# First MoE: the chunks of w1 meet the states two at a time, at the first step of a batch, and one of the two uses banks of that batch's outputs

## The chip, the cores and the metric

One core of a Trainium2 chip runs the kernel in one launch. The metric is device time in microseconds (us) of that core; lower is better. The kernel before was run three times; its median is 1619.7 us.

## The reference, cut to what matters

An attention between tokens and 32 states per batch and head feeds a first mixture of 8 experts (w1 of each 512 x 1024, w2 1024 x 512), and that feeds a second one. The change is in the first mixture, whose reference is

```python
def _moe_ref(x, w_gate, w1, w2):
    ...
    for e in range(E):
        h = np.maximum(x @ w1[e], 0.0)
        ye = h @ w2[e]
        out += P[:, e:e + 1] * ye
```

Here x has 2176 rows: each of the 4 batches has 512 token rows and 32 state rows. They make 17 tiles of 128 rows; the 17th holds the 128 state rows of all batches.

## The kernel before, in words

All factors are split into a high and a low float32r part, and each product is three matmuls: high by high, high by low, low by high. A token row of x is a softmax-weighted sum of states, x = a S. So the kernel never multiplies token rows by w1: it forms the products of the states with w1 once per expert (`states_w1`, L594), stores them in DRAM (`sw_rows`), reads them back as `swraw`, splits them (`swh`, `swl`), and the hidden rows of a batch are a times these products.

**The loop.** Experts 0 to 7, and in each 32 steps (`i`, with `ls = i % 32`): 4 batches of 8 chunks of 128 hidden columns. On TensorE a step is `hidden(i + 1)` (L806, 6 matmuls of 512 columns into bank 0), then whatever is hung into the step, then `output(i)` (L825, 12 matmuls, three into each of banks 4 to 7, which hold the four output tiles of the batch over its 8 steps). Bank 0 is single: ScalarE takes its high part with a ReLU (`high_h`, L1132), VectorE the low part (`low_h`, L1460), and only then may the next `hidden` write it; `output(i)` covers that time. At a batch's last step VectorE adds the four tiles to `acc` (`add_block`, L1475); the first step of the next batch waits for these adds, tile by tile (`acc_done`).

**What is hung into the steps.** While expert e runs, the next expert `ce = e + 1` is prepared: its 8 chunks of w1 (two halves of 512 columns by four chunks of 128 rows) meet the state rows (`rows_w1`, 3 matmuls of 128 rows into bank 1, which gather over the four chunks of a half) and the states (`states_w1`: 3 products, each of them two matmuls that contract over 64 rows, one into bank 2 and one into bank 3). The steps are in `chunk_steps(e)`. After the fourth chunk of a half ScalarE takes the ReLU of bank 1 (`relu_rows`, L1139), and at `turn_steps(e)` TensorE transposes it (`turn`, bank 1). At `states_out_steps(e)` the state rows of expert e meet w2 (`states_out`, also in bank 1), and `add_rows` adds them.

**Around a chunk.** ScalarE copies both banks of products to the ring `swout` (`keep_sw`, L1127), then splits chunk m + 2 (`high_w1(m + 2)`, L1110), and VectorE takes its low part (`low_w1`, L1445). The split copies `w1h` and `w1l` have room for two chunks, the raw ring `w1raw` for three. ScalarE and VectorE work through their instructions in program order, without a scheduler. SyncE's DMA queue, in program order too, has for each chunk of a step: wait for both copies, store them (two DMAs of 256 KB, L360), load w1 chunk m + 3 (256 KB, L344); then the step's loads of `swraw` (L373) and of w2 (L351). Where its waits are met, it runs ahead of the step. In the first expert's steps two chunks share a step twice (steps 25 and 28), one wholly after the other; in experts 1 to 6 of this kernel none do.

In the names below, `chunk_of(m)` gives expert, half and chunk; `m - 2 * CD` is the number of the stored product.

Of the kernel before, what the change touches and what calls it, by code (L numbers as in the profile page):

```python
# [13 lines left out]
def attention_then_two_moes(nc, x, state, w_gate, w1, w2, r_gate, r_out_gate, r_w1, r_w2, out, x2_rows):  # L14
# [36 lines left out]
    def chunk_steps(e):  # L51
        return [24, 25, 25, 26, 28, 28, 29, 30] if e == 0 else [11, 13, 15, 17, 20, 22, 24, 26]

    def turn_steps(e):
        return [27, 31] if e == 0 else [19, 28]
# [5 lines left out]
    def states_out_steps(e):  # L61
        return [23] * 8 if e == 0 else [2, 3, 4, 5, 6, 7, 8, 9]
# [8 lines left out]
    with ctx:  # L71
# [474 lines left out]
        def _(pe):  # L546
# [278 lines left out]
            def output(i):  # L825
# [4 lines left out]
                for j in range(J):  # L830
                    if fc == 0 and i >= CF:
                        pe.wait_ge(acc_done, (i // CF - 1) * J + j + 1)
                    ts = slice(j * P, (j + 1) * P)
                    mm(PS[:, 4 + j, :], hTh[:, i % 2, ts], w2h[:, fc, :], start=(fc == 0), stop=False)  # L834
                    mm(PS[:, 4 + j, :], hTh[:, i % 2, ts], w2l[:, fc, :], start=False, stop=False)  # L835
                    last = mm(PS[:, 4 + j, :], hTl[:, i % 2, ts], w2h[:, fc, :], start=False, stop=(fc == CF - 1))  # L836
                    if fc == CF - 1:
                        last.then_inc(y_tile, 1)
# [4 lines left out]
            def states_out(e, fc):  # L843

                pe.wait_ge(w2_ready, e * CF + fc + 1)
                pe.wait_ge(sT_lo, 2 * e + 2)
                mm(PS[:, 1, :], sTh[:, fc, :], w2h[:, fc, :], start=(fc == 0), stop=False)
# [37 lines left out]
            for i in range(STEPS):  # L885
# [8 lines left out]
                for m in chunks_at(i):  # L894
                    ce, half, c = chunk_of(m)
                    pe.wait_ge(w1_lo, m + 1)
                    if ce:
                        if c == 0 and half == 0:
                            pe.wait_ge(ysum_added, ce)
# [3 lines left out]
                        if m == 4 * CD:  # L903
                            pe.wait_ge(sT_lo, 2)
                            pe.wait_ge(s_relu, 2)
                        pe.wait_ge(sw_out[0], m - 2 * CD)
                        pe.wait_ge(sw_out[1], m - 2 * CD)
                        states_w1(m, 2)
                    else:
# [3 lines left out]
                        rows_w1(m, rows_bank(0, half))  # L913
                k = turn_at(i)
                if k is not None:
                    if k == 0:
                        pe.wait_ge(lg1_max, 1)
                    if k == 1:
                        pe.wait_ge(sT_lo, 1)
                    turn(k)  # L920
# [125 lines left out]
        def _(act):  # L1046
# [225 lines left out]
            for i in range(STEPS):  # L1272
# [7 lines left out]
                for m in chunks_at(i):  # L1280
                    ce, half, c = chunk_of(m)
                    if ce:
                        keep_sw(m - 2 * CD, 0, 2)
                        keep_sw(m - 2 * CD, 1, 3)
# [90 lines left out]
        def _(dve):  # L1375
# [228 lines left out]
            for i in range(STEPS):  # L1604
# [11 lines left out]
                for m in chunks_at(i):  # L1616
                    if m + 2 < CHUNKS:
# [205 lines left out]
```

## Time and profile before

| | us |
|---|---|
| runs of the kernel before | 1619.7, 1616.66, 1619.8 (median 1619.7) |
| the profiled execution: its time | 1622.05 |
| its span in the trace | 1620.3 |
| TensorE busy, share of the span | 1556.9, 96% |
| VectorE busy | 632.5, 39% |
| ScalarE busy | 516.3, 32% |
| DMA, mean of the span | 89 GB/s |

The profiled execution is 2.4 us above the median of the runs, and its span 1.75 us below its own time. In the trace a matmul's bar is longer than its share of the engine, since neighbours overlap: read the distance from one start to the next. Bars of ScalarE and VectorE overlap a little in the same way. L600 has two matmuls in a row of the time line ("x2"), which run side by side.

### The profile page before, as it was taken

What the parts mean: (1) busy time and instruction counts of PE and PEld (TensorE: products, weight loads), DVE (VectorE), ACT (ScalarE), POOL (GpSimd) and SP (SyncE); (2) the same over time, 40 slices, a digit from 0 to 9 for tenths busy, and PEclk for the clock granted to TensorE, in tenths of its full rate; (3) what the DMA queues carried; (4) which work ended last, traced back from release to release, by engine and by line L of the source; (5) the groups of instructions that cost most, each with busy time, mean ns of one, the idle gap of its engine ahead of it and who ended that gap; (6) DMA issues with size and microseconds to landing.
All of it is one profiled execution on the core that took longest, in us unless ns stands there. A gap on an engine that the chain in (4) does not pass through costs nothing.

```text
span 1620.3 us, 20524 instructions
## 1 busy us (share of the span) xinstructions
PE 1556.9 (96%) x7288; PEld 1258.0 (78%) x7289; DVE 632.5 (39%) x1010; ACT 516.3 (32%) x873; POOL 53.6 (3%) x73
## 2 busy tenths in 40 slices
PE   4899999999999999999999999999999996999997
PEld 3687868877877887788778877877888885888885
DVE  4545464334333523342333334333422226535221
ACT  4433343233223413331332234223312222435121
POOL 1000000000000000000000000000000001111110
PEclk9889999999999999999999999999999987999998
DMA  7530134134213412330332034112310233444110
GB/s 195 158 85 27 53 112 155 34 103 124 60 53 104 124 33 78 109 115 12 104 124 85 27 105 130 52 55 95 100 32 27 91 130 130 146 147 138 39 41 15
DMA packets 111908, 143.57 MB, mean 89 GB/s; under 512 B 33040, under 2 KB 65808, under 8 KB 111824
## 3 DMA queue, kind: packets, MB, share of 16 engines
q1 hardware_dynamic: 107104, 131.70, 25.8%
q0 software_dynamic: 3200, 9.70, 1.8%
q10 hardware_dynamic: 1520, 1.05, 0.2%
q8 instruction: 53, 0.87, 0.2%
q14 instruction: 31, 0.25, 0.1%
HBM read 99.93 MB, written 43.25 MB: 88 GB/s over the span
## 4 chain that ended last, share of the span: by engine, by line
PE 92%; DVE 3%; DMA 2%; ACT 1%; issue 1%; SPq 0%; ACTq 0%; POOL 0%; DVEq 0%; POOLq 0%
PE PS L834 15%; PE PS L835 14%; PE PS L836 14%; PE PS L820 7%; PE PS L822 7%; PE PS L821 7%; PE PS L600 3%; PE PS L982 2%; PE PS L1005 2%; PE PS L1007 2%; PE PS L983 2%; PE PS L984 2%; PE PS L1006 2%; PE PS L590 1%; PE PS L992 1%; PE PS L874 1%
## 5 line engine op out<-in xcount | busy, mean ns | idle before, releaser
L834 PE MATMUL PS<-w2h,hTh 128*128 128x512 f32 x1024 | 408.8, 399 | 0.0
L835 PE MATMUL PS<-w2l,hTh 128*128 128x512 f32 x1024 | 400.0, 391 | 0.0
L836 PE MATMUL PS<-w2h,hTl 128*128 128x512 f32 x1024 | 399.4, 390 | 0.0
L1460 DVE SCALAR_TENSOR_TENSOR hTl<-PS,hTh 128x512 fp32r<-128x512 f32 x256 | 177.0, 691 | 559.3 <-ACT hTh L1132 559.1
L1132 ACT ACTIVATE hTh<-PS 128x512 fp32r<-128x512 f32 x256 | 153.0, 598 | 672.0 <-PE PS L822 672.0
L834 PEld LDWEIGHTS PS<-w2h,hTh 128*128 128x128 f32 x1024 | 192.8, 188 | 61.9 <-DVE hTl L1460 18.9
L836 PEld LDWEIGHTS PS<-w2h,hTl 128*128 128x128 f32 x1024 | 192.6, 188 | 41.1
L835 PEld LDWEIGHTS PS<-w2l,hTh 128*128 128x128 f32 x1024 | 192.9, 188 | 37.2
L820 PE MATMUL PS<-aTh,swh 128*128 128x512 f32 x512 | 201.5, 394 | 9.2 <-DVE swl L1456 8.0
L822 PE MATMUL PS<-aTh,swl 128*128 128x512 f32 x512 | 199.8, 390 | 0.0
L821 PE MATMUL PS<-aTl,swh 128*128 128x512 f32 x512 | 199.8, 390 | 0.0
L820 PEld LDWEIGHTS PS<-aTh,swh 128*128 128x128 f32 x512 | 96.4, 188 | 30.1 <-DVE swl L1456 8.2
L822 PEld LDWEIGHTS PS<-aTh,swl 128*128 128x128 f32 x512 | 96.4, 188 | 20.2
L821 PEld LDWEIGHTS PS<-aTl,swh 128*128 128x128 f32 x512 | 96.4, 188 | 19.3
L1456 DVE TENSOR_TENSOR swl<-swraw,swh 128x512 fp32r<-128x512 f32 x128 | 87.3, 682 | 34.4 <-ACT swh L1120 34.4
L1445 DVE TENSOR_TENSOR w1l<-w1raw,w1h 128x512 fp32r<-128x512 f32 x68 | 46.7, 692 | 100.8 <-ACT w1h L1110 100.7
L1475 DVE SCALAR_TENSOR_TENSOR acc<-PS,prob,acc 128x512 f32<-128x512 f32 x119 | 81.9, 745 | 3.7 <-PE PS L836 3.4
L1127 ACT ACTIVATE swout<-PS 128x512 f32<-128x512 f32 x122 | 66.8, 596 | 44.7 <-PE PS L600 42.3
L1120 ACT ACTIVATE swh<-swraw 128x512 fp32r<-128x512 f32 x128 | 79.9, 624 | 2.1 <-DMA swraw<-sw_rows 2.0
L1450 DVE TENSOR_TENSOR w2l<-w2raw,w2h 128x512 fp32r<-128x512 f32 x64 | 44.2, 691 | 72.5 <-ACT w2h L1114 72.3
L982 PE MATMUL PS<-wsplit,xgTh 128*128 x160 | 64.9, 405 | 5.7 <-DVE xgTl L1739 3.1
L1114 ACT ACTIVATE w2h<-w2raw 128x512 fp32r<-128x512 f32 x64 | 40.4, 631 | 92.4 <-PE PS L836 92.4
(225 smaller groups left out, 1586.2 us busy)
## 6 DMA issues: line engine op xcount, KB each, us to landing
sw_rows<-swout SPq DMA_DIRECT2D x128, 256.0 KB, 2.4
swraw<-sw_rows SPq DMA_DIRECT2D x512, 64.0 KB, 2.2
raw<-in_moe_w SPq DMA_DIRECT2D x10, 2048.0 KB
w1raw<-in_moe_w SPq DMA_DIRECT2D x69, 256.0 KB, 3.1
w2raw<-in_moe_w SPq DMA_DIRECT2D x64, 256.0 KB, 2.8
x_in<-in_x SPq DMA_DIRECT2D x16, 256.0 KB, 4.6
x_rows<-acc SPq DMA_DIRECT2D x16, 256.0 KB, 2.7
w1raw<-in_moe_w ACTq DMA_DIRECT2D x3, 256.0 KB, 6.9
```

What stands on the lines that cost most here:

```text
L820: mm(o, swh[:, r, g, fs], aTh[:, g, cols], start=(g == 0), stop=False)
L821: mm(o, swh[:, r, g, fs], aTl[:, g, cols], start=False, stop=False)
L822: last = mm(o, swl[:, r, g, fs], aTh[:, g, cols], start=False, stop=(g == G - 1))
L834: mm(PS[:, 4 + j, :], hTh[:, i % 2, ts], w2h[:, fc, :], start=(fc == 0), stop=False)
L835: mm(PS[:, 4 + j, :], hTh[:, i % 2, ts], w2l[:, fc, :], start=False, stop=False)
L836: last = mm(PS[:, 4 + j, :], hTl[:, i % 2, ts], w2h[:, fc, :], start=False, stop=(fc == CF - 1))
L982: mm(o, xgTh[:, c, :], w_hi, start=(c == 0), stop=False)
L1120: A(swh[:, q % SW_RING, :, :], swraw[:, q % SW_RING, :, :], ACT.Copy).then_inc(sw_hi, 1)
L1132: A(hTh[:, i % 2, :], PS[:, 0, :], ACT.Relu).then_inc(h_hi, 1)
L1456: V.tensor_tensor(swl[:, r, :, :], swraw[:, r, :, :], swh[:, r, :, :].bitcast(F32), ALU.subtract).then_inc(sw_lo, 1)
L1460: V.scalar_tensor_tensor(out=hTl[:, i % 2, :], in0=PS[:, 0, :], scalar=0.0, in1=hTh[:, i % 2, :].bitcast(F32), op0=ALU.max, op1=ALU.subtra ...
L1475: return V.scalar_tensor_tensor(out=acc[:, t, :], in0=PS[:, bank, :], scalar=weight, in1=acc[:, t, :], op0=ALU.mult, op1=ALU.add)
```

## The change: what it does

Experts 1 to 6 (the first expert keeps its way):

- `chunk_steps` becomes 0, 0, 8, 8, 16, 16, 24, 24: two chunks in the first step of each batch. TensorE does the rows of both (`rows_w1`), then the states of the first into banks 4 and 5, once the previous batch's tiles 0 and 1 are added, then the states of the second into banks 2 and 3.
- `output(i)` of such a step takes its tiles in the order 2, 3, 0, 1, and tiles 0 and 1 wait until the first chunk's products are copied out of banks 4 and 5.
- ScalarE copies the products' first bank and VectorE the second one (before, ScalarE did both).
- `turn_steps` becomes 15 and 27, `states_out_steps` 9, 9, 10, 11, 12, 12, 13, 13, with the waits that bank 1 needs then. Expert 7 keeps 2 to 9.

No matmul is added or taken away.

```diff
--- before.py
+++ after.py
@@ -49,17 +49,24 @@
 
 
     def chunk_steps(e):
-        return [24, 25, 25, 26, 28, 28, 29, 30] if e == 0 else [11, 13, 15, 17, 20, 22, 24, 26]
+        return [24, 25, 25, 26, 28, 28, 29, 30] if e == 0 else [0, 0, 8, 8, 16, 16, 24, 24]
 
     def turn_steps(e):
-        return [27, 31] if e == 0 else [19, 28]
+        return [27, 31] if e == 0 else [15, 27]
 
     LOGITS_STEP = 18
     FIRST_CHUNK_STEPS = [18, 18, 19, 19, 20, 20, 21, 21]
     FIRST_TURN_STEPS = [20, 22]
 
     def states_out_steps(e):
-        return [23] * 8 if e == 0 else [2, 3, 4, 5, 6, 7, 8, 9]
+        if e == 0:
+            return [23] * 8
+        return [9, 9, 10, 11, 12, 12, 13, 13] if e + 1 < E else [2, 3, 4, 5, 6, 7, 8, 9]
+
+
+
+    def products_bank(m):
+        return 4 if m >= 6 * CD and m % 2 == 0 else 2
 
     def rows_bank(e, half):
         return 3 if e == 0 and half else 1
@@ -827,9 +834,12 @@
                 if i % XS < CF:
                     pe.wait_ge(w2_ready, e * CF + fc + 1)
                 pe.wait_ge(h_lo, i + 1)
-                for j in range(J):
+                after_products = e and chunks_at(i)
+                for j in (2, 3, 0, 1) if after_products else range(J):
                     if fc == 0 and i >= CF:
                         pe.wait_ge(acc_done, (i // CF - 1) * J + j + 1)
+                    if after_products and j < 2:
+                        pe.wait_ge(sw_out[j], chunks_at(i)[0] - 2 * CD + 1)
                     ts = slice(j * P, (j + 1) * P)
                     mm(PS[:, 4 + j, :], hTh[:, i % 2, ts], w2h[:, fc, :], start=(fc == 0), stop=False)
                     mm(PS[:, 4 + j, :], hTh[:, i % 2, ts], w2l[:, fc, :], start=False, stop=False)
@@ -844,6 +854,8 @@
 
                 pe.wait_ge(w2_ready, e * CF + fc + 1)
                 pe.wait_ge(sT_lo, 2 * e + 2)
+                if fc == 0 and 0 < e < E - 1:
+                    pe.wait_ge(s_relu, 2 * e + 3)
                 mm(PS[:, 1, :], sTh[:, fc, :], w2h[:, fc, :], start=(fc == 0), stop=False)
                 mm(PS[:, 1, :], sTh[:, fc, :], w2l[:, fc, :], start=False, stop=False)
                 last = mm(PS[:, 1, :], sTl[:, fc, :], w2h[:, fc, :], start=False, stop=(fc == CF - 1))
@@ -896,27 +908,37 @@
                     pe.wait_ge(w1_lo, m + 1)
                     if ce:
                         if c == 0 and half == 0:
-                            pe.wait_ge(ysum_added, ce)
+                            pe.wait_ge(ysum_added, 1)
+                            pe.wait_ge(sT_lo, 2 * ce)
                         if c == 0 and half == 1:
                             pe.wait_ge(sT_lo, 2 * ce + 1)
                         rows_w1(m, 1)
                         if m == 4 * CD:
-                            pe.wait_ge(sT_lo, 2)
                             pe.wait_ge(s_relu, 2)
-                        pe.wait_ge(sw_out[0], m - 2 * CD)
-                        pe.wait_ge(sw_out[1], m - 2 * CD)
-                        states_w1(m, 2)
+                        if e == 0:
+                            pe.wait_ge(sw_out[0], m - 2 * CD)
+                            pe.wait_ge(sw_out[1], m - 2 * CD)
+                            states_w1(m, 2)
                     else:
                         if c == 0:
                             pe.wait_ge(lgT_ready, B + 1)
                             pe.wait_ge(sr_lo, B)
                         rows_w1(m, rows_bank(0, half))
+                if e and chunks_at(i):
+                    first, second = chunks_at(i)
+                    pe.wait_ge(acc_done, (i // CF - 1) * J + 2)
+                    states_w1(first, 4)
+                    pe.wait_ge(sw_out[0], first - 2 * CD)
+                    pe.wait_ge(sw_out[1], first - 2 * CD)
+                    states_w1(second, 2)
                 k = turn_at(i)
                 if k is not None:
                     if k == 0:
                         pe.wait_ge(lg1_max, 1)
                     if k == 1:
                         pe.wait_ge(sT_lo, 1)
+                    if k % 2 == 0 and e:
+                        pe.wait_ge(ysum_added, e + 1)
                     turn(k)
                 if i == 0:
                     pe.wait_ge(sw_out[0], 6)
@@ -1280,8 +1302,10 @@
                 for m in chunks_at(i):
                     ce, half, c = chunk_of(m)
                     if ce:
-                        keep_sw(m - 2 * CD, 0, 2)
-                        keep_sw(m - 2 * CD, 1, 3)
+                        bank = products_bank(m)
+                        keep_sw(m - 2 * CD, 0, bank)
+                        if e == 0:
+                            keep_sw(m - 2 * CD, 1, bank + 1)
                     if c == CD - 1:
                         relu_rows(2 * ce + half)
                 k = turn_at(i)
@@ -1614,6 +1638,9 @@
                 if k is not None:
                     low_rows(k)
                 for m in chunks_at(i):
+                    if e:
+                        keep_sw(m - 2 * CD, products_bank(m) + 1)
+                for m in chunks_at(i):
                     if m + 2 < CHUNKS:
                         low_w1(m + 2)
                 attention_beside(i)
```

**TensorE at a chunk.** Before, a single chunk in a step of expert 1: the last two rows of `hidden`, the rows' product (L609 to L611), the states' (L600), the output's first rows.

```order
L821 MATMUL PS<-aTl,swh 128x512
L822 MATMUL PS<-aTh,swl 128x512
L609 MATMUL PS<-w1h,xsh 128x512
L610 MATMUL PS<-w1l,xsh 128x512
L611 MATMUL PS<-w1h,xsl 128x512
L600 MATMUL PS<-w1h,stTh 128x512 x2
L600 MATMUL PS<-w1l,stTh 128x512 x2
L600 MATMUL PS<-w1h,stTl 128x512 x2
L834 MATMUL PS<-w2h,hTh 128x512
L835 MATMUL PS<-w2l,hTh 128x512
```

Now, at step 0 of expert 1 (line numbers are those of the changed file: L616 to L618 are the rows' product, L607 the states', L844 on the output):

```order
L829 MATMUL PS<-aTh,swl 128x512
L616 MATMUL PS<-w1h,xsh 128x512
L617 MATMUL PS<-w1l,xsh 128x512
L618 MATMUL PS<-w1h,xsl 128x512
L616 MATMUL PS<-w1h,xsh 128x512
L617 MATMUL PS<-w1l,xsh 128x512
L618 MATMUL PS<-w1h,xsl 128x512
L607 MATMUL PS<-w1h,stTh 128x512 x2
L607 MATMUL PS<-w1l,stTh 128x512 x2
L607 MATMUL PS<-w1h,stTl 128x512 x2
L607 MATMUL PS<-w1h,stTh 128x512 x2
L607 MATMUL PS<-w1l,stTh 128x512 x2
```

The 64-row matmuls of two chunks stand together, so TensorE goes over to them and back once for two chunks.

**ScalarE around a chunk.** Before, expert 1, a chunk at an odd step, between two high parts of hidden rows:

```order
L1120 ACTIVATE swh<-swraw 128x512
L1132 ACTIVATE hTh<-PS 128x512
L1127 ACTIVATE swout<-PS 128x512 x2
L1110 ACTIVATE w1h<-w1raw 128x512
L1132 ACTIVATE hTh<-PS 128x512
```

Now, expert 1, step 24 (L1149 is the copy to `swout`, L1161 the ReLU of bank 1, L1132 the split of w1, L1136 that of w2, L1154 the high part of the hidden rows, L1142 that of `swraw`):

```order
L1142 ACTIVATE swh<-swraw 128x512
L1149 ACTIVATE swout<-PS 128x512 x2
L1161 ACTIVATE srelu<-PS 128x512
L1132 ACTIVATE w1h<-w1raw 128x512 x2
L1136 ACTIVATE w2h<-w2raw 128x512
L1154 ACTIVATE hTh<-PS 128x512
```

The two copies are now one of each chunk, and two splits of w1 stand in a row ahead of the next hidden rows; the second of them splits a chunk whose load stands in SyncE's queue behind the first chunk's stores of this same step.

## Rows read from the trace of the kernel before

**Rows 1.** Busy time by stretch: stretch, sum, busy PE, PEld, DVE, ACT, POOL, clock, DMA, GB/s.
```profile
500.00:680.00 180.00, 180.00 (x812) 143.86 (x811) 65.12 (x99) 56.15 (x100) 0.00 (x0) 1.00 0.27 84
```
**Rows 2.** Waits of PE: engine, line, releaser: us in total, times, longest.
```profile
PE PS L820 <- DVE hTl L1460: 1.3, 2, 0.7
```
**Rows 3.** Time line of PE, expert 2, step 11: start, duration, line, operands, count.
```profile
509.33 0.39 PE L609 MATMUL PS<-w1h,xsh 128*128 128x512 f32 x1
...
510.10 0.50 PE L600 MATMUL PS<-w1h,stTh 64*128 64x512 f32 x2
...
510.99 0.50 PE L834 MATMUL PS<-w2h,hTh 128*128 128x512 f32 x1
...
513.84 0.39 PE L820 MATMUL PS<-aTh,swh 128*128 128x512 f32 x1
...
517.92 0.39 PE L820 MATMUL PS<-aTh,swh 128*128 128x512 f32 x1
```
**Rows 4.** Time line of PE at the start: two chunks' states in a row.
```profile
41.84 0.53 PE L600 MATMUL PS<-w1h,stTh 64*128 64x512 f32 x2
...
42.67 0.40 PE L600 MATMUL PS<-w1h,stTh 64*128 64x512 f32 x2
...
43.46 0.51 PE L820 MATMUL PS<-aTh,swh 128*128 128x512 f32 x1
```
**Rows 5.** Time line of ACT, the chunk of rows 3.
```profile
509.53 0.60 ACT L1132 ACTIVATE hTh<-PS 128x512 fp32r<-128x512 f32 x1 [3.48 <-PE PS L822]
...
511.10 1.09 ACT L1127 ACTIVATE swout<-PS 128x512 f32<-128x512 f32 x2 [0.45 <-PE PS L600]
```
**Rows 6.** Time line of SyncE's DMA queue, the chunk of rows 3.
```profile
512.60 0.46 SPq L344 DMA_DIRECT2D w1raw<-in_moe_w  x1
```
**Rows 7.** Time line of SyncE's DMA queue, first expert, step 25.
```profile
220.40 0.35 SPq L351 DMA_DIRECT2D w2raw<-in_moe_w  x1
...
221.75 0.50 SPq L344 DMA_DIRECT2D w1raw<-in_moe_w  x1
223.04 0.81 SPq L360 DMA_DIRECT2D sw_rows<-swout  x2
```
**Rows 8.** The same queue, step 28: the stores behind the load of 242.87.
```profile
243.43 1.03 SPq L360 DMA_DIRECT2D sw_rows<-swout  x2
```
**Rows 9.** Loads of w1raw, issue to landing: 300 to 1100 us; at 221.75, 232.44, 242.87.
```profile
DMA to landing us min/median/max: 2.6/3.1/4.4
...
DMA to landing us min/median/max: 4.2/4.2/4.2
...
DMA to landing us min/median/max: 3.7/3.7/3.7
...
DMA to landing us min/median/max: 4.7/4.7/4.7
```
**Rows 10.** Time line of ACT, first expert, behind step 28's chunks.
```profile
247.57 0.63 ACT L1110 ACTIVATE w1h<-w1raw 128x512 fp32r<-128x512 f32 x1 [3.17 <-DMA w1raw<-in_moe_w]
248.11 0.61 ACT L1114 ACTIVATE w2h<-w2raw 128x512 fp32r<-128x512 f32 x1
248.63 0.58 ACT L1132 ACTIVATE hTh<-PS 128x512 fp32r<-128x512 f32 x1
```
**Rows 11.** Time line of DVE there.
```profile
248.24 0.69 DVE L1445 TENSOR_TENSOR w1l<-w1raw,w1h 128x512 fp32r<-128x512 f32 x1 [3.11 <-ACT w1h L1110]
248.84 0.68 DVE L1450 TENSOR_TENSOR w2l<-w2raw,w2h 128x512 fp32r<-128x512 f32 x1
249.45 0.68 DVE L1460 SCALAR_TENSOR_TENSOR hTl<-PS,hTh 128x512 fp32r<-128x512 f32 x1
```
**Rows 12.** Time line of DVE, then of PE, at a stall of PE.
```profile
231.00 0.68 DVE L1460 SCALAR_TENSOR_TENSOR hTl<-PS,hTh 128x512 fp32r<-128x512 f32 x1
```
```profile
231.83 0.47 PE L820 MATMUL PS<-aTh,swh 128*128 128x512 f32 x1 [0.61 <-DVE hTl L1460]
```
**Rows 13.** Groups of DVE by line: busy us, mean ns.
```profile
L1490 DVE TENSOR_SCALAR acc<-acc,prob 128x512 f32<-128x512 f32 x17 | 8.1, 479 | 0.0
```

## The prediction

> **What bounds the kernel now.** I read four views in this order: busy time by stretch, TensorE's waits, its time line around one chunk, and the time lines of ScalarE, VectorE and SyncE's queue around the same chunk and around the two places where the kernel already has two chunks in a step. In the middle of the run TensorE is busy for 180 us of 180, at the full clock, while VectorE has 65 and ScalarE 56 [rows 1]. So only TensorE's own instructions, and new waits in front of them, can move the time. Its waits on the low part of the hidden rows are two in all, 1.3 us [rows 2]; both are in the first expert.
>
> A step without a chunk is 18 matmuls and takes 517.92 - 513.84 = 4.08 us, or 0.227 us for one [rows 3]. The step with a chunk goes from 509.33 to 513.84: 4.51 us for 18 places (three row products, three pairs of 64-row matmuls side by side, twelve of the output), which would be 4.08. **0.43 us of it is no work at all**: 0.09 before the 64-row matmuls, 0.11 in the first of them, and the same on the way back. It is the same at all 48 chunks of experts 1 to 6 (mean 0.436, by the starts of the same instructions). The Trainium skill (TensorEngine Tiling, Key Properties) says that changing the tiling mode drains the engine, and changing the tile alone does not; that agrees with this row and the next ones.
>
> **What is saved.** 48 chunks become 24 pairs, so 24 times the way there and back falls away. That two chunks in a row pay it once is in the trace: at the start, six pairs of 64-row matmuls stand together, 41.84 to 43.46 = 1.62 us, and the second chunk begins without a gap [rows 4]. One chunk alone takes 510.99 - 510.10 = 0.89 us [rows 3], and three more places at 0.227 make 1.57; the second chunk so costs 0.04 more than bare places. The gain is 24 x (0.436 - 0.04) = 9.5 us, at most 24 x 0.436 = 10.5.
>
> **What is added or moved, at no cost.** The rows' products, `states_out` and the turns are the same matmuls at other steps; they contract over 128 rows and pay nothing for their place. Tiles 0 and 1 are added long before TensorE wants banks 4 and 5, since VectorE's four adds lie under the six matmuls of `hidden` and the six row products; an add that came later would stop TensorE for its whole delay. The wait of `output` on the copies: the copy starts 1.00 us behind the first 64-row matmul (511.10 against 510.10) and takes some 0.6 [rows 5, 3], VectorE's a like time; TensorE comes to tile 0 after three more pairs and six matmuls of tiles 2 and 3, so 3.15 us behind that matmul. The cover is 1.4 us. If it were gone, each us late is a us 24 times. VectorE takes over 48 of ScalarE's copies and has 115 us of 180 to spare; they stand ahead of its own splits of w1, which wait longer. In SyncE's queue the loads of `swraw` now stand behind the stores of both chunks, but their split is two steps away, some 8 us, and the products are used four steps after that.
>
> **The wait that I expect.** Call Z the start of the first row product of a pair step. The step has 24 places and one change there and back: the next `hidden` starts at Z + 5.9 and ends at Z + 7.25, and the one after it must start at Z + 9.98. Between these, ScalarE and VectorE split the hidden rows; the regular chain starts 0.20 behind the end [rows 5] and would be through 1.07 us early. But ScalarE now has two splits of w1 ahead of it in its order. The second one is of a chunk whose load is issued only behind the stores of the pair's first chunk. A single chunk's load is issued at 512.60, 2.50 behind its first 64-row matmul [rows 6, 3]; in the pair this matmul is at Z + 1.45, so the load is issued at Z + 3.95. Call its landing time L. ScalarE starts the split at Z + 4.0 + L. Behind it come (247.57 as zero) the low part of w1 at 0.67, w2's low part at 1.27, the hidden rows' low part at 1.88, which takes 0.68 [rows 10, 11]; TensorE goes on 0.15 behind the end of the latter (231.00 + 0.68, then 231.83) [rows 12]. Without a w2 split in the step the hidden rows' part moves up to 1.27. So TensorE goes on at Z + 6.10 + L at steps 0 and 16, and at Z + 6.71 + L at step 24, where a w2 chunk is split too. It waits if **L is over 3.88 at steps 0 and 16, or over 3.27 at step 24**. At step 8 two `states_out` in step 9 give 1.36 more, so nothing. In expert 1 `scale_tile`, 0.48 long [rows 13], stands in between and takes some 0.42 off each bound. A stall costs 0.07 more than its wait, at the first matmul behind it.
>
> Bounds for L: over the middle of the run single loads land after 2.6 to 4.4 us, median 3.1 [rows 9], with no store behind them. At the two places with a pair they took 4.2 (a store 1.3 us behind) and 4.7 (0.56 behind) [rows 7 to 9], but both also had a w2 load ahead of them in the queue (220.40), as had the one of 3.7, with no store close behind. Take the w2 load's share out (3.7 - 3.1) and the store behind adds 0.5 to 1.0. The new loads have no w2 ahead and a store 0.5 behind: L = 3.6 to 4.1. I take 3.7, nearer the low end, since loads of `swraw` right behind the single loads add nothing visible.
>
> The sum with L = 3.7: step 24 of experts 2 to 5, 4 x (0.43 + 0.07) = 2.0; expert 1, 2 x (0.24 + 0.07) + (0.85 + 0.07) = 1.5; the scatter of L, some 0.05 at each of the 10 other steps 0 and 16, 0.5. (Expert 6 loads nothing at step 24.) Together 4.0. Net 9.5 - 4.0 = 5.5 us. The profiled execution would go from 1622.05 to 1616.5; it stands 2.4 above the median, and against the median of 1619.7 that is **1614.2 us**, or 0.34% less.
>
> A rule speaks for a smaller L: the Trainium skill (DMA: Bandwidth & Descriptors, Queues, rings and completion order) has each DMA engine take descriptors in ring order, so that stores behind a load should not hold it up. Against it speak the two rows above, 4.2 and 4.7 with a store behind and 3.7 without, though they are few.
>
> **Rivals.**
>
> 1. *The whole gain.* The store behind does not delay the load, and L stays at 3.1 to 3.3. For it: the single loads, with reads close behind, have a median of 3.1. (By the Trainium skill's ring order, above, this is how it would go.) Against: the three rows at pairs. Stalls: expert 1's step 24 alone, 0.2 to 0.5, and a little scatter. 9.5 - 0.8 = 8.7 less: 1611.
> 2. *The stall eats the gain, or more.* Load and stores get in each other's way as at 242.87, L = 4.7. Then 10 x (0.82 + 0.07) + 4 x (1.43 + 0.07) + expert 1, 2 x 1.31 + 1.92 = 8.9 + 6.0 + 4.5 = 19.4 of stall, net 9.9 **slower**: 1629.6. It begins to lose from L of about 4.15. For it: it is the one load of the trace that has a store as close behind. Against: its own stores, ahead of it, were also slow, which the new places need not be. In the middle, L = 4.2: 3.9 + 4.0 + 3.0 = 10.9 of stall, 1621.
> 3. *The change doesn't do what it says.* If TensorE paid at every new bank or tile of weights, the second chunk would pay again, and the gain would be near 0 with the stalls left: 1620 to 1624. Rows 4 speak against it, in which both change.
>
> **How the numbers follow.** My forecast (L 3.4 to 3.9, 1611.5 to 1617) 0.42; the whole gain 0.28; L about 4.2, a wash, 0.15; L 4.5 and over, slower, 0.12; the third rival 0.03. A measurement of this kernel tells 0.2% from no change, 3.2 us; so faster is 0.42 + 0.28 but for its upper edge, 0.70; same 0.15; slower 0.15. The range leaves out the case at 4.5 and over: low is the gain of 10.5 without any stall, 1609.2, and somewhat less because one of the runs of before lies 3 us under the other two, 1608.5; high is L = 4.2 with a little over, 1622. The likeliest case has its own range within it.
>
> **What would show it.** In the profile after, the starts of the 64-row matmuls: six pairs within 1.6 us, 24 times, and the second chunk without a gap. The landing of w1raw's loads at pair steps near 3.7, the other of each pair longer. ScalarE waiting for a DMA ahead of L1132 of the changed file, 23 times (all pairs but the last), 2 to 3 us each. TensorE's waits on the hidden rows' low part: 5 to 12 more, 2 to 5 us in all, at steps 2 and 18 of expert 1 and 26 of experts 1 to 5, none at 10. No wait of the output for the copies. I am wrong if these waits are 10 us and more, if the 64-row matmuls still pay twice, or if another engine's wait stands before L827 or L844.

## The result and the profile after

| | us |
|---|---|
| changed kernel, median of 7 runs | 1614.24 (1612.94 to 1615.48) |
| kernel before, median of 7 runs beside it | 1618.85 (1616.66 to 1619.8) |
| ratio | 0.9971, 95% interval 0.9960 to 0.9983 |
| forecast | 1614.2, range 1608.5 to 1622 |
| profiled execution: its time, its span | 1614.24, 1612.5 (before 1622.05, 1620.3) |

The change is worth 4.6 us, 0.29%. The two profiled executions lie 7.8 us apart; 2.6 of that is behind the first mixture, in code that is the same. There the traces of this study that have the same values there differ by as much among themselves (from the first matmul of expert 7's output to the end of the span 445.2 to 449.2 us), so it is not of the change; the execution of before stood 3.2 us above its median. From the first matmul of expert 0's output to that of expert 7's the two differ by 5.2 us (46.96 to 1171.31 before, 47.00 to 1166.11 after). Where a part is compared below, it is from the first matmul of expert 1's output to that of expert 7's. This part repeats well: the kernel before takes 908.04 us there, the changed kernel 900.2 in its first profile and 902.2 in its second. (The difference of before and after is larger here, since the changed kernel has done its first pair's products ahead of expert 1's output.)

The time line of TensorE in the profile after, at step 8 of expert 1 (start, duration, line, operands; L618 is the rows' product, L607 the states', L844 the output, L827 the next hidden rows):

```profile
300.60 0.39 PE L618 MATMUL PS<-w1h,xsl 128*128 128x512 f32 x1
300.92 0.50 PE L607 MATMUL PS<-w1h,stTh 64*128 64x512 f32 x2
301.25 0.40 PE L607 MATMUL PS<-w1l,stTh 64*128 64x512 f32 x2
301.49 0.39 PE L607 MATMUL PS<-w1h,stTl 64*128 64x512 f32 x2
301.72 0.40 PE L607 MATMUL PS<-w1h,stTh 64*128 64x512 f32 x2
301.95 0.39 PE L607 MATMUL PS<-w1l,stTh 64*128 64x512 f32 x2
302.18 0.39 PE L607 MATMUL PS<-w1h,stTl 64*128 64x512 f32 x2
302.50 0.50 PE L844 MATMUL PS<-w2h,hTh 128*128 128x512 f32 x1
302.84 0.40 PE L845 MATMUL PS<-w2l,hTh 128*128 128x512 f32 x1
```

This answers to [rows 3, 4]. The reader is to see six pairs from 300.92 to 302.50, 1.58 us (0.89 for three before), with the long spacing (0.32 to 0.34, where 0.23 is the rule) only at the way there and at the way back: nothing is paid at 301.72, where bank and weights change. Over the 24 pair steps the excess over bare places is 0.450 us each, 10.8 in all; before it was 48 times 0.436, 20.9. That is 10.1 us less.

What came in its place, in the waits of TensorE and of ScalarE (who waited, for whom, us in total, times, longest):

```profile
PE PS L827 <- DVE hTl L1484: 4.6, 8, 0.9
```
```profile
ACT w1h L1132 <- DMA w1raw<-in_moe_w: 84.1, 26, 7.3
```

Before, the first of these was 1.3 us in 2 [rows 2], and ScalarE waited 3 times for w1raw. Six waits of TensorE are new, 3.3 us, and 23 of ScalarE's, 2 to 4 us each. How one becomes the other stands in the queue of SyncE, ScalarE, VectorE and TensorE at step 0 of expert 1, in that order:

```profile
265.97 0.81 SPq L367 DMA_DIRECT2D sw_rows<-swout  x2
266.82 0.45 SPq L351 DMA_DIRECT2D w1raw<-in_moe_w  x1
267.32 1.94 SPq L367 DMA_DIRECT2D sw_rows<-swout  x2
269.30 0.43 SPq L351 DMA_DIRECT2D w1raw<-in_moe_w  x1
```
```profile
266.53 0.62 ACT L1132 ACTIVATE w1h<-w1raw 128x512 fp32r<-128x512 f32 x1
271.00 0.63 ACT L1132 ACTIVATE w1h<-w1raw 128x512 fp32r<-128x512 f32 x1 [3.84 <-DMA w1raw<-in_moe_w]
271.54 0.58 ACT L1154 ACTIVATE hTh<-PS 128x512 fp32r<-128x512 f32 x1
```
```profile
271.66 0.69 DVE L1469 TENSOR_TENSOR w1l<-w1raw,w1h 128x512 fp32r<-128x512 f32 x1 [3.78 <-ACT w1h L1132]
272.27 0.48 DVE L1514 TENSOR_SCALAR acc<-acc,prob 128x512 f32<-128x512 f32 x1
272.67 0.68 DVE L1484 SCALAR_TENSOR_TENSOR hTl<-PS,hTh 128x512 fp32r<-128x512 f32 x1
```

The load of 266.82 stands behind the two stores of the first chunk and lands 4.2 us later, at 271.0. The split of it (ACT, 271.00) stands in program order ahead of the hidden rows' high part (271.54). On VectorE the low part and `scale_tile` stand ahead of the hidden rows' low part (272.67 to 273.35), and TensorE, whose last output matmul began at 272.64, begins the next hidden rows 0.63 us later than it would have.

The busy time of the same stretch as [rows 1] (columns as there):

```profile
500.00:680.00 180.00, 178.85 (x808) 145.37 (x808) 70.02 (x106) 49.61 (x88) 0.00 (x0) 1.00 0.26 78
```

VectorE has 5 us more, ScalarE 7 less: the copies that went over. The clock is the full one, as before.

### The profile page after: what moved, and what is told of

The parts are those of the page before. It is cut to its first block, busy times and chain, and to the rows that moved or that the text cites. A ratio compares the mean times of both kernels' runs of the same rounds, so it can differ in the third digit from the quotient of the medians.

```text
span 1612.5 us, 20553 instructions
## 1 busy us (share of the span) xinstructions
PE 1546.3 (96%) x7288; PEld 1258.8 (78%) x7289; DVE 662.4 (41%) x1058; ACT 492.5 (31%) x825; POOL 53.5 (3%) x73
## 4 chain that ended last, share of the span: by engine, by line
PE 89%; DVE 4%; DMA 3%; ACT 1%; issue 1%; SPq 0%; DVEq 0%; ACTq 0%; POOL 0%; POOLq 0%
PE PS L844 14%; PE PS L845 13%; PE PS L846 13%; PE PS L827 7%; PE PS L829 7%; PE PS L828 7%; PE PS L607 3%; PE PS L1004 2%; PE PS L1027 2%; PE PS L1005 2%; PE PS L1006 2%; PE PS L1029 2%; PE PS L1028 2%; DMA w1raw<-in_moe_w 2%; PE PS L597 1%
## 5 line engine op out<-in xcount | busy, mean ns | idle before, releaser
L844 PE MATMUL PS<-w2h,hTh 128*128 128x512 f32 x1024 | 406.1, 397 | 0.0
L1154 ACT ACTIVATE hTh<-PS 128x512 fp32r<-128x512 f32 x256 | 152.7, 596 | 632.6 <-PE PS L829 632.6
L844 PEld LDWEIGHTS PS<-w2h,hTh 128*128 128x128 f32 x1024 | 192.8, 188 | 53.5 <-issue 12.1
L827 PE MATMUL PS<-aTh,swh 128*128 128x512 f32 x512 | 202.1, 395 | 12.6 <-DVE swl L1480 8.0
L827 PEld LDWEIGHTS PS<-aTh,swh 128*128 128x128 f32 x512 | 96.4, 188 | 36.0 <-issue 8.6
L1142 ACT ACTIVATE swh<-swraw 128x512 fp32r<-128x512 f32 x128 | 79.9, 624 | 2.1 <-DMA swraw<-sw_rows 2.0
L1132 ACT ACTIVATE w1h<-w1raw 128x512 fp32r<-128x512 f32 x72 | 45.1, 630 | 85.3 <-DMA w1raw<-in_moe_w 84.1
L1027 PE MATMUL PS<-wsplit,hsTh 128*128 x160 | 64.7, 405 | 2.6 <-DVE hsTl L1772 2.6
```

What stands on the lines that cost most here:

```text
L827: mm(o, swh[:, r, g, fs], aTh[:, g, cols], start=(g == 0), stop=False)
L1027: mm(PS[:, 5, :], hsTh[:, c, :], w_hi, start=(c == 0), stop=False)
L1154: A(hTh[:, i % 2, :], PS[:, 0, :], ACT.Relu).then_inc(h_hi, 1)
```

## The experiments

All ratios are to the kernel before, on the same chip; the changed kernel's own is 0.9971, and 0.9969 when run again. Edits are to the changed kernel unless the text says otherwise. One thousandth is 1.6 us.

### The changed kernel once more

> The changed kernel once more, as the yardstick of this group. Both theories: 0.997 of before, TensorE's waits on the hidden rows' low part some 4.6 us in 8. If the landing times above 4 us of w1's loads are set by the place (chunk, expert), they stand at the same pair steps as in the first profile (expert 1 steps 0 and 16, expert 2 steps 8 and 24, expert 3 step 16, expert 4 steps 8 and 24); if they are chance, at others.

Measured: 1617.03 against 1621.75 us, ratio 0.9969 (0.9957 to 0.9980). Seven new waits on the hidden rows (in the first profile it was six: eight, less the first expert's two).

```profile
PE PS L827 <- DVE hTl L1484: 6.0, 9, 1.1
```

The landing of the load that ScalarE waits for, us, by pair step, in this trace, in that of the first profile, and in three of the experiments below, in whose pair steps the loads stand in the queue behind the first stores too:

```
                            e1:0  e1:8  e1:16  e2:8  e2:24  e3:16  e4:8  e4:24  e5:0  e5:16  e6:0
first profile                4.2   3.2   4.5    4.0   4.3    4.4    4.9   4.4    3.3   3.2    3.8
once more                    4.6   3.2   4.5    3.3   4.3    4.2    4.8   4.6    3.3   4.3    4.6
store behind loads           4.1   3.4   4.1    3.6   4.6    4.7    4.3   4.1    3.6   4.4    3.9
ScalarE copies all           3.6   3.2   4.4    3.5   4.6    4.5    4.5   4.6    3.4   3.2    4.3
one source for w1            4.3   3.4   4.0    3.8   4.5    4.1    4.9   4.2    3.5   3.4    4.4
```

The long landings are not chance: five places (expert 1 step 16, 2 step 24, 3 step 16, 4 steps 8 and 24) have 4.0 or more in all five traces, where about a third of all 23 places have it in each; others (1 step 8, 5 step 0) have it in none of the five. Those of 1 step 0, 5 step 16 and 6 step 0 come and go. Three more experiments below (the chunks apart, the tiles in order, the same two banks) leave the order of the queue alone too. There the five places have 4.0 or more in 13 of 15 cases, but 1 step 8 has it once, and so has 5 step 0. So the place counts, and is not all.

### Loads of w1 ahead of the stores

```diff
+                if e:
+                    for m in chunks_at(i):
+                        if m + 3 < CHUNKS:
+                            load_w1(m + 3)
                 for m in chunks_at(i):
                     if m >= 4 * CD:
                         store_sw(m - 2 * CD)
-                    if m + 3 < CHUNKS:
+                    if m + 3 < CHUNKS and not e:
                         load_w1(m + 3)
```

> In pair steps both loads of w1 stand in the queue ahead of the stores of that step, and so start as early as their buffer is free. My theory (TensorE waits because the second split of w1 waits for its load): ScalarE's waits for w1raw fall from 84 us to the first expert's 13, TensorE's waits on the hidden rows' low part in experts 1 to 6 (3.3 us and some 1.5 of slow first matmuls) go away, 4.8 us less than the changed kernel, some 9.5 less than before, 0.9942 of it. Rival (the second split, the copies on VectorE or the order of ScalarE's work delay the hidden rows, and the load only coincides): the waits stay, 0.997.

Measured: 1610.90 us, ratio 0.9933 (0.9914 to 0.9952), by the ratios 5.8 us less than the changed kernel (by the medians beside each other 6.1); 4.8 was expected. TensorE's waits on the hidden rows are the first expert's two again, ScalarE's for w1raw 12.8 us in 3. The time line of ScalarE at step 0 of expert 1:

```profile
266.07 1.29 ACT L1153 ACTIVATE swout<-PS 128x512 f32<-128x512 f32 x2 [1.14 <-PE PS L611]
267.26 1.14 ACT L1136 ACTIVATE w1h<-w1raw 128x512 fp32r<-128x512 f32 x2
271.07 0.60 ACT L1158 ACTIVATE hTh<-PS 128x512 fp32r<-128x512 f32 x1 [2.66 <-PE PS L833]
```

Both splits run at once, and ScalarE is free 2.7 us before the hidden rows come. Nothing else was touched: copies, second split and order are as in the changed kernel, so the rival that blamed those falls. The stall was the load's. From the first output of expert 1 to that of expert 7 this kernel takes 894.8 us and the changed one 900.2: the stalls had cost 5.3. In the second trace of the changed kernel, where the landings were longer, it is 902.2, and they cost 7.4.

### Loads of w1 behind the stores of both chunks

```diff
                 for m in chunks_at(i):
                     if m >= 4 * CD:
                         store_sw(m - 2 * CD)
-                    if m + 3 < CHUNKS:
+                    if m + 3 < CHUNKS and not e:
+                        load_w1(m + 3)
+                for m in chunks_at(i):
+                    if m + 3 < CHUNKS and e:
                         load_w1(m + 3)
```

> In pair steps both loads of w1 stand behind the stores of both chunks. My theory: the load is issued some 1.3 us later (two more issues, and the second chunk's copies) and with 512 KB more ahead of it, so the split starts some 1.5 to 2 us later, and nearly every pair step but step 8 stalls: 10 x 1.3 + 4 x 1.9 + 5.7 + 1.2 = 27 us of stall with 1.5 us, against 4.8: 22 us slower than the changed kernel or more, 1.011 of before. Rival (load incidental): within 1 us of the changed kernel.

Measured: 1652.84 us, ratio 1.0205 (1.0182 to 1.0229), 38 us more than the changed kernel by the ratios, 36 by the medians beside each other.

```profile
PE PS L830 <- DVE hTl L1487: 29.4, 21, 2.5
```

The dose works in the direction and at the places expected: 19 new waits against 6, now at step 8 of experts 2 and 4 too. Start to start they cost 31 us against 4.5. So the waits came near the 27 us estimated. From the output of expert 1 to that of expert 7 this kernel takes 34 us more than the changed one: 27 are these waits. The other 7 were not foreseen, and they are the clock's: behind the waits at experts 3 (step 18), 4 (step 26), 5 (step 18) and 6 (step 2), the granted clock falls to 0.50, 1.2 GHz, and matmuls start 0.43 us apart and not 0.23. Busy time of one such stretch, columns as in [rows 1]:

```profile
669.00:671.60 2.60, 2.60 (x8) 2.01 (x7) 1.29 (x2) 1.12 (x2) 0.00 (x0) 0.50 0.27 79
```

The four stretches are 13.7 us together, which at full clock would be 6.8 less. Ahead of them TensorE had waited 2.0, 2.4, 1.8 and 2.5 us. Waits of 1.8, 1.9 and 2.5 us at three other steps were not followed by a fall, so length alone does not decide it. In this part of the run no other trace of the study has the clock under 1.00. In time 22 us was expected: the waits were about as forecast, the clock's part was missing.

### The chunks apart again

```diff
+                        elif m % 2 == 0:
+                            pe.wait_ge(acc_done, (i // CF - 1) * J + 2)
+                            states_w1(m, 4)
+                        else:
+                            pe.wait_ge(sw_out[0], m - 1 - 2 * CD)
+                            pe.wait_ge(sw_out[1], m - 1 - 2 * CD)
+                            states_w1(m, 2)
...
-                if e and chunks_at(i):
-                    first, second = chunks_at(i)
-                    pe.wait_ge(acc_done, (i // CF - 1) * J + 2)
-                    states_w1(first, 4)
-                    pe.wait_ge(sw_out[0], first - 2 * CD)
-                    pe.wait_ge(sw_out[1], first - 2 * CD)
-                    states_w1(second, 2)
```

> The changed kernel with the rows' and the states' products of one chunk, then those of the other, so that TensorE goes over to 64-row matmuls and back twice in a pair step. My theory: 24 x 0.43 = 10.3 us are paid again; but the first chunk's states come 0.68 us sooner and the step is 0.43 longer, so the loads have 1.1 us more and the stalls of 4.8 us go: +5.5 us, 1619.7 us or 1.0005 of before, with 0.43 us of excess for each of 48 chunks in the trace. Rival (the gain comes from moving the work to the batches' first steps, not from the pairing): 0.997, as the changed kernel.

Measured: 1622.54 against 1621.75 us, ratio 1.0003 (0.9991 to 1.0015), where 1.0005 was expected. The time line of TensorE at the same step as above:

```profile
299.61 0.50 PE L607 MATMUL PS<-w1h,stTh 64*128 64x512 f32 x2
299.94 0.40 PE L607 MATMUL PS<-w1l,stTh 64*128 64x512 f32 x2
300.18 0.39 PE L607 MATMUL PS<-w1h,stTl 64*128 64x512 f32 x2
300.50 0.50 PE L616 MATMUL PS<-w1h,xsh 128*128 128x512 f32 x1
300.84 0.40 PE L617 MATMUL PS<-w1l,xsh 128*128 128x512 f32 x1
301.07 0.39 PE L618 MATMUL PS<-w1h,xsl 128*128 128x512 f32 x1
301.39 0.50 PE L607 MATMUL PS<-w1h,stTh 64*128 64x512 f32 x2
```

The three row products between the two groups bring the second way back and there; no new wait on the hidden rows is in the trace. So the gain is that of the 64-row matmuls standing together: new steps, two banks and shared copies alone give nothing that can be told.

### The second chunk's stores behind the step's other loads

```diff
+                late = None
                 for m in chunks_at(i):
                     if m >= 4 * CD:
-                        store_sw(m - 2 * CD)
+                        if e and m % 2:
+                            late = m - 2 * CD
+                        else:
+                            store_sw(m - 2 * CD)
...
+                if late is not None:
+                    store_sw(late)
```

> In pair steps the stores of the second chunk stand in the queue behind the step's other loads (w1, swraw, w2), so that only reads are behind the load that ScalarE waits for. If a store close behind slows the load, as I took it to: the landing time of the first load of a pair falls from a median of 3.4 and a mean of 3.64 us to the 3.1 of single chunks, none above 3.5 or so; stalls fall to 1 us; 3.5 us less than the changed kernel, 0.995 of before. If ring order holds and the long landings come from something else: mean and scatter of the landing stay, some over 4, and the time is 0.997 of before.

Measured: 1617.11 against 1620.94 us, ratio 0.9975 (0.9963 to 0.9987): as the changed kernel. Seven new waits, and the landing times of all 23 first loads have a mean of 3.8 us, against 3.7 in the first profile and 3.8 in the second. The long landings stand at the same places, with two more (expert 2 step 16, expert 4 step 0: 4.2 both). But the queue is not empty where the stores were: the pair's second load of w1, 256 KB like each of the two stores, now stands 0.5 us behind the first (in the changed kernel 1.5 to 3.2). What is shown is that **stores close behind the load slow it no more than another load there does**, and that the long landings do not come from them. That nothing behind a load slows it is not shown.

### The output's tiles in order

```diff
-                for j in (2, 3, 0, 1) if after_products else range(J):
+                for j in range(J):
```

> The output of a pair step takes its tiles in the order 0, 1, 2, 3, so that tile 0 waits at once for the copies of banks 4 and 5. The copies end some 1.7 us behind the first 64-row matmul plus 0.15, TensorE arrives after 1.6: a wait of some 0.3 us in 24 steps, with the slow first matmul 7 us slower than the changed kernel; but a step that is 0.3 longer takes 0.3 us off each stall, 6 x 0.3 = 1.8: +5 us, 1.000 of before. Rival (the copies are done in time anyway): 0.997.

Measured: 1619.21 us, ratio 0.9989 (0.9976 to 1.0002): 3 us more than the changed kernel. The time line of TensorE at step 0 of expert 1:

```profile
263.81 0.40 PE L607 MATMUL PS<-w1h,stTl 64*128 64x512 f32 x2
264.29 0.47 PE L844 MATMUL PS<-w2h,hTh 128*128 128x512 f32 x1
264.59 0.40 PE L845 MATMUL PS<-w2l,hTh 128*128 128x512 f32 x1
```

From 263.81 to 264.29 it is 0.48 us where it was 0.32; over the 24 pairs the excess grows by 3.0 us, 0.13 each (the next spacing is shorter again, 0.30 for 0.34). So the copies are late by that little without the order 2, 3, 0, 1, and with it early by the 1.36 us of two tiles, less 0.13.

### Both chunks into the same two banks

```diff
-        return 4 if m >= 6 * CD and m % 2 == 0 else 2
+        return 2
...
-                    states_w1(first, 4)
-                    pe.wait_ge(sw_out[0], first - 2 * CD)
-                    pe.wait_ge(sw_out[1], first - 2 * CD)
+                    states_w1(first, 2)
+                    pe.wait_ge(sw_out[0], second - 2 * CD)
+                    pe.wait_ge(sw_out[1], second - 2 * CD)
```

> Both chunks' products go to banks 2 and 3, the second behind the copies of the first. The copies end 1.7 us behind the first 64-row matmul and TensorE arrives after 0.8: a wait of 1.0 us in 24 steps, 24 us; the stalls (4.8 us) go, since the step is 1.0 us longer: +19 us against the changed kernel, 1.009 of before. The way over is paid once still, or partly again behind the wait. Rival: the copies overlap with the second chunk, no more than 5 us.

Measured: 1637.51 us, ratio 1.0105 (1.0087 to 1.0123), 22 us more than the changed kernel. Time line and waits of TensorE:

```profile
300.55 0.39 PE L607 MATMUL PS<-w1h,stTl 64*128 64x512 f32 x2
301.85 0.50 PE L607 MATMUL PS<-w1h,stTh 64*128 64x512 f32 x2 [0.91 <-DVE swout L1451]
302.16 0.42 PE L607 MATMUL PS<-w1l,stTh 64*128 64x512 f32 x2
```
```profile
PE PS L607 <- DVE swout L1451: 24.4, 25, 2.6
```

(The 2.6 is one wait at the start of the run, which the changed kernel has too; the other 24 are the pairs.)

Start to start a pair step loses 1.3 - 0.23 = 1.07 us at the wait and 0.1 at the matmuls behind it, 28 us in 24 steps; the stalls on the hidden rows shrink from 4.5 to 0.5. This is what the two borrowed banks are for.

### ScalarE makes all copies

```diff
-                        if e == 0:
-                            keep_sw(m - 2 * CD, 1, bank + 1)
+                        keep_sw(m - 2 * CD, 1, bank + 1)
...
-                for m in chunks_at(i):
-                    if e:
-                        keep_sw(m - 2 * CD, products_bank(m) + 1)
```

> ScalarE copies all four banks of a pair, as before the change, instead of one bank of each chunk. The store of the second bank starts as it did in single steps, the load at the same time; ScalarE's first split of w1 moves back by 1 us, the second still waits for its load. Theory: within 1 us of the changed kernel, 0.997. If the share of copies matters (the second chunk's stores and the next load later, the wait of tile 1 longer), 2 to 4 us slower.

Measured: 1618.45 against 1620.94 us, ratio 0.9981 (0.9970 to 0.9991). Five new waits on the hidden rows, 4.6 us start to start, as in the changed kernel. From expert 1's output to expert 7's it takes 900.6 us, the changed kernel 900.2 and 902.2 in its two traces. VectorE's share of the copies gives nothing that can be told; the ratios' distance, 2 us, lies within their intervals.

### Loads first, in the kernel before

The same edit to SyncE's queue as above, made to the kernel before the change.

> The kernel before with the loads of w1 ahead of the stores in experts 1 to 6. A single chunk's load there is wanted one chunk later at the earliest, and ScalarE waited for none of them. My theory: no change, 1.000 of before, so that what loads first gives the changed kernel is the stall alone. Rival (the earlier loads help in themselves, by less contention): 0.997.

Measured: 1619.70 against 1623.03 us, ratio 0.9991 (0.9976 to 1.0006), no difference that can be told; from expert 1's output to expert 7's both take 908.04 us, so the earlier loads give nothing by themselves. The landing of single loads fell from a median of 3.1 us [rows 9] to 2.8 (mean 3.2 to 2.8). Two things went at once: the stores 0.4 us ahead of the load, and most of the `swraw` loads 0.6 us behind it, which are now issued before it. Nobody waited for it either way.

### Loads first, in the first expert too

```diff
+                for m in chunks_at(i):
+                    if m + 3 < CHUNKS:
+                        load_w1(m + 3)
                 for m in chunks_at(i):
                     if m >= 4 * CD:
                         store_sw(m - 2 * CD)
-                    if m + 3 < CHUNKS:
-                        load_w1(m + 3)
```

> As loads first on the changed kernel, and in the first expert too, where ScalarE waits 2.0 and 3.2 us for the second chunk's load at steps 25 and 28. Theory: those waits go, and with them one or both of TensorE's two waits on the hidden rows (1.3 us and some 0.3 of slow matmuls): 0.5 to 1.6 us less than loads first, 0.9930 of before, not to be told from loads first by the times, but by the waits of the trace.

Measured: 1608.57 against 1623.03 us, ratio 0.9923 (0.9905 to 0.9941), the fastest version of the study. TensorE has no wait on the hidden rows' low part left, the first expert's two included; ScalarE waits for w1raw only at the start:

```profile
ACT w1h L1133 <- DMA w1raw<-in_moe_w: 8.5, 2, 6.7
```

### One source for w1

```diff
             def load_w1(m):
...
+                e = min(e, 1)
```

> The changed kernel, but experts 2 to 7 are given expert 1's w1 (the values of the first mixture are other ones). If the long landings of some pair steps' loads (over 4 us at expert 1 steps 0 and 16, expert 2 step 24, expert 3 step 16, expert 4 steps 8 and 24, expert 6 step 0) come from where in memory that chunk of w1 stands, they now recur in each expert at the same steps, or are gone. If they come from the rest of the queue (stores' places, what runs beside them), they stand at the same pair steps as before.

Measured: one run of 1639.71 us, which says nothing on the change: with other values in the first mixture, the time behind it grew by 23 us (the likely reason, not looked into, is that the second mixture then sorts its rows otherwise). In the first mixture it has the changed kernel's time: 901.2 us from expert 1's output to expert 7's, against 900.2. The long landings stand where they stood (last line of the table), and do not recur in each expert. So where the chunk of w1 lies in memory is not what makes them long.

## Why the prediction was right, and where it was not

**What is saved.** Right: 9.5 us forecast, 10.1 measured. The second chunk in a row costs 0.015 us over bare places, not 0.04; the row at the start that gave 0.04 (1.62 less 1.57 is rather 0.05) stood directly behind matmuls at a granted clock of 0.50, and its first spacing was 0.37 us, where the pairs have 0.33. The chunks apart give the whole of it back, which shows that the pairing is the cause. Rival 3 is out.

**The wait.** Right in mechanism and size, and mostly in the places: of the seven named, five came (expert 1 steps 2, 18 and 26, experts 2 and 4 step 26). Those of experts 3 and 5 at step 26 did not, as the landings of 3.2 and 3.4 us there were short, and expert 3 step 18 came, where only scatter had been allowed for. With the step's bounds (3.88 us at steps 0 and 16, 3.27 at step 24, 0.42 less in expert 1) and the measured landings, the six stalls come out as follows:

```
            landing   bound   expected   measured, start to start
e1 step 0     4.2     3.46      0.74       0.63
e1 step 16    4.5     3.46      1.04       0.98
e1 step 24    3.2     2.85      0.35       0.31
e2 step 24    4.3     3.27      1.03       1.02
e3 step 16    4.4     3.88      0.52       0.45
e4 step 24    4.4     3.27      1.13       1.05
```

(The table names the pair step that issues the load; the wait stands two steps on.) Together they are 4.5, with 0.08 behind each in a slow matmul some 5.0, and by the difference to loads first 5.3, where 4.0 was forecast. No stall at step 8, though the longest landing of all (4.9) is there: two `states_out` in the next step cover it, as forecast. Moving the loads ahead takes the stalls away, moving them back multiplies them.

**The landing time.** Its mean was right, for a reason that does not hold as given, and in this there is luck. I took 3.7 us; the 23 loads have a mean of 3.7. But I had it from "the store behind adds 0.5 to 1.0", and with a load in the stores' place behind it the mean is the same. So it is no price of a store. That something directly behind costs about 0.5 is still possible: the means are 3.2 for single loads in the kernel before and 3.7 in the pairs, and, with no store ahead, 2.8 for single loads (loads first, in the kernel before) and 3.3 for the first of a pair with the second 0.5 behind it (loads first, in the changed kernel). In each comparison more than one thing differs, so the reason stays open. The landing is not one value with a scatter either, as I had it, but 3.1 to 3.8 at most places and 4.0 to 4.9 at some that recur. The 4.2 and 4.7 of [rows 9] may have been of the second kind, and the step that reasoned from them to a price of the store fell. The Trainium skill (DMA: Bandwidth & Descriptors, Queues, rings and completion order) states that each DMA engine consumes descriptors in ring order; whether therefore nothing behind a load can slow it, no run here shows, since in each pair something of 256 KB stands close behind. Rival 1, whose landing would have stayed at 3.1 to 3.3, did not come about all the same, and rival 2 needed a mean near 4.7.

**At no cost.** Right for tile adds, moved products and turns: nothing new stands in TensorE's waits. The cover of the copies was put at 1.4 us; it measures 1.2 (1.36 less the 0.13 by which tiles in order wait). VectorE's share of the copies, costed at nothing, moves the first mixture by 0.4 us, less than two traces of one kernel differ.

**The sum.** With the first profile's stalls, -10.1 + 5.3 = -4.8, against -9.5 + 4.0 = -5.5 in the forecast; by the medians beside each other -4.6. That the forecast of 1614.2 meets the measured 1614.24 is partly luck: it was set against a median of three runs of before that lay 0.9 above that of seven, and the stalls of a single execution range from 5.3 to 7.4.

**Open:** what makes the landing long at the recurring places. Neither stores behind nor the chunk's own place in memory does. The traces say where to look. At the long places the store issued 0.5 us ahead of the load is itself late. In the first profile it landed after 3.9 to 4.8 us at the seven long places, and after 2.5 to 3.0 at 15 of the 16 others; in the second one after 4.1 to 4.7 at eight, and after 2.5 or 2.6 at all others. These are the stores ahead of the loads of expert 1, steps 16 and 8:

```profile
DMA to landing us min/median/max: 4.4/4.4/4.4
```
```profile
DMA to landing us min/median/max: 2.6/2.6/2.6
```

So it is not the load alone that is late: what makes it so takes the store ahead of it too. The link is looser in two other traces: where ScalarE makes all copies, the stores ahead of the six long loads took 2.7 to 3.9 us (2.3 to 2.8 at the others), and with the second stores behind the loads two of nine long loads have a store of 2.8 or less ahead. With the loads ahead of the stores only 2 of 23 first loads are at 4.0 or more (7 and 8 in the changed kernel), with a mean of 3.3. But those loads also start at other times, and what the stores write and what else runs there was not tried.

## What to carry to other kernels

Matmuls of another row tiling cost a way there and back, here 0.44 us, whether three pairs or six stand between: put them together, and pay with banks, not with waits. Before two prefetches are put where one was, ask of the second whose wait comes first in each queue: here its load stood behind stores that it had no need to wait for, and one engine's program order turned that into a stall of TensorE two instructions later. A load whose buffer is long free belongs ahead of the stores; that edit was free and worth as much as the change itself, and nothing that can be told in the kernel where nobody waited. A stall of TensorE can cost more than its own length: behind four of the longer ones the clock fell to half.

## What the runs showed of the hardware that was not expected

- Two 256 KB stores close behind a 256 KB load in the same queue lengthened its landing no more than another such load there (mean 3.7 us against 3.8). Single loads without stores close ahead, and mostly without loads close behind, landed a little sooner (median 2.8 us against 3.1).
- A load that landed late had a late store just ahead of it in the queue: 3.9 to 4.8 us for the store where the load took 4.0 to 4.9, 2.5 to 3.0 at 15 of the 16 other places (first profile).
- Long landings of equal loads recur by their place in the program: five places of 23 had 4.0 us or more in all five executions of four kernels, where most others had 3.1 to 3.8.
- With 19 stalls of TensorE of 0.7 to 2.7 us, the granted clock fell to 0.50 (1.2 GHz) in four stretches, 13.7 us in all, each begun within 1.5 us of the end of a wait of 1.8 to 2.5 us; no fall came in this part of the run in the traces whose waits were 1.4 us or less.
- A change of bank and of weights within a row tiling costs 0.015 us or less in a pair step (0.450 us of excess against 0.436).
